# Recurrent attention with two feed-forward stages: r and k of tiles 5 to 23 turned in 32 by 32 blocks on VectorE

## The edit

From tile 5 (`TURN`) on, r and k are loaded a second time, in blocks: 32 tokens on 32 partitions, and in the row four blocks of 32 tokens, each with 32 (or the last 16) of a head's 48 columns. VectorE's `transpose`, which turns each 32 by 32 block by itself, then writes `rT` or `kT` at once, and a second VectorE operation multiplies by the powers of w in place. TensorE's transposes, ScalarE's two copies and `scale_r` end for these tiles; `scale_k` stays, for the updates. The blocks take two times 16 transfers a tile, on SyncE's queue, into buffers that exist once each. `powers` gets a place of its own; to make room, `above` has one buffer instead of two.

```diff
+QT = P // HALF
+TURN = B + 1
+    r_b, k_b = (a.rearrange("b (q two) (n a t) d -> b n two t q a d", two=2, a=QT, t=HALF) for a in (r, k))
-    above = here("above", [P, 2, CT])
+    above = here("above", [P, CT])
+    powers = here("powers", [P, NPAIR, P])
+    k_blk = here("k_blk", [P, NPAIR, QT, HALF])
+    r_blk = again("r_blk", [P, NPAIR, QT, HALF], FP32, sc_at - 4 * H * DP * 4)
@@ sync
-                wait(sp, "r_scaled", it - 2 * B)
+                wait(sp, "r_scaled", min(it - B, TURN - 1) - B)
+        def load_blocks(it):
+            n, b = it // B, it % B
+            for j, (dst, src) in enumerate(((r_blk, r_b), (k_blk, k_b))):
+                if it == TURN:
+                    sp.wait_ge(blanked, 2)
+                else:
+                    wait(sp, ("r_turned", "k_turned")[j], it - 1 - TURN)
+                for s in range(4):
+                    low, high = ((0, HALF), (HALF, D))[s % 2]
+                    for pr in range(NPAIR):
+                        sp.dma_start(dst[s * HALF:(s + 1) * HALF, pr, :, 0:high - low],
+                                     src[b, n, s // 2][:, pr, :, low:high]).then_inc(blk_loaded[j], 16)
         load_v(7)
+        load_blocks(TURN)
         for it in range(2 * B, NTILE):
             load_rk(it)
             load_v(it)
+            load_blocks(it - 2)
+        load_blocks(NTILE - 2)
+        load_blocks(NTILE - 1)
@@ gpsimd
+        def blank_blocks():
+            pool.memset(k_blk[:, :, :, :], 0.0).then_inc(blanked, 1)
+            wait(pool, "rt_done", TURN - 1)
+            pool.memset(r_blk[:, :, :, :], 0.0).then_inc(blanked, 1)
@@ scalar
-                if attn and f % 4 == 2 and it + 1 < NTILE:
+                if attn and f % 4 == 2 and it + 1 < TURN:
                     turned_k(it + 1)
-                wait(act, "g_sum", c, f - 1)
-                raises(act.activation(above[:, f % 2], h_ps[f % 2][:, :], ACT.Relu, bias=minus_one[:, :]), "over")
+                wait(act, "g_sum", c, f)
+                raises(act.activation(above[:, :], h_ps[f % 2][:, :], ACT.Relu, bias=minus_one[:, :]), "over")
...
-                    if it + 1 < NTILE:
+                    if it + 1 < TURN:
                         turned_r(it + 1)
@@ vector
+        def turn_k(it):
+            dve.wait_ge(blk_loaded[1], (it - TURN + 1) * 256)
+            wait(dve, "sc_done", it - 1)
+            raises(dve.transpose(set_a.kT[:, :], k_blk[:, :, :, :].rearrange("p q a t -> p (q a t)")), "k_turned")
+            wait(dve, "k_turned", it - TURN)
+            raises(dve.tensor_tensor(over_pairs(set_a.kT), over_pairs(set_a.kT), powers[:, :, ::-1], ALU.mult), "kt_sb")
+        def turn_r(it):
+            dve.wait_ge(blk_loaded[0], (it - TURN + 1) * 256)
+            wait(dve, "y_done", it - 1)
+            raises(dve.transpose(set_a.rT[:, :], r_blk[:, :, :, :].rearrange("p q a t -> p (q a t)")), "r_turned")
+            wait(dve, "r_turned", it - TURN)
+            raises(dve.tensor_tensor(over_pairs(set_a.rT), over_pairs(set_a.rT), powers[:, :, :], ALU.mult), "rt_sb")
...
+                if attn and f % 4 == 0 and it >= TURN:
+                    turn_r(it)
...
-                    if it + 1 < NTILE:
+                    if it + 1 < TURN:
                         scale_r(it + 1)
+                if attn and f % 4 == 2 and TURN <= it + 1 < NTILE:
+                    turn_k(it + 1)
```

More of the change, by code:

```diff
@@ L186, in stage_ab @@
     mid = here("mid", [P, NM, CT])
-    above = here("above", [P, 2, CT])
+    above = here("above", [P, CT])
+    xbuf_at = used[0]
     xbuf = here("xbuf", [P, KD, CT])
@@ L196, in stage_ab @@
     attn_at = used[0]
-    tab_r, tab_k = here("tab_r", [P, H, D]), here("tab_k", [P, H, D])
+    tab_r, tab_k = again("tab_r", [P, H, D], FP32, xbuf_at + CT * 4), here("tab_k", [P, H, D])
+    powers = here("powers", [P, NPAIR, P])
+    k_blk = here("k_blk", [P, NPAIR, QT, HALF])
     u_rep = here("u_rep", [P, H, D])
@@ L245, in stage_ab @@
     e_sb, e_sq = xsq[0:E, 1, 0:HD], xsq[0:E, 2, 0:HD]
-    powers = xbuf[:, 0, :].rearrange("p (q t) -> p q t", q=NPAIR)
     flip = xsq[:, 0, 0:P]
@@ L262, in stage_ab @@
     v_loaded = [sem(f"v_loaded{i}") for i in range(B)]
+    blk_loaded = [sem("r_blk_loaded"), sem("k_blk_loaded")]
+    blanked = sem("blk_blanked")
     xT_stored = sem("xT_stored")
@@ L266, in stage_ab @@
     S = {n: sem(n) for n in ("scaled", "ru_done", "ruk_done", "q_ready", "vz_done", "diag_done", "rt_done", "kt_done", "rt_sb", "kt_sb",
-                             "k_scaled", "r_scaled", "sc_done", "masked", "diag_act", "u_done", "y_done", "halved", "summed", "stated", "x_hi", "x_lo", "h_done",
+                             "k_scaled", "r_scaled", "r_turned", "k_turned", "sc_done", "masked", "diag_act", "u_done", "y_done", "halved", "summed", "stated", "x_hi", "x_lo", "h_done",
                              "clamped", "over", "squared", "g_sum", "g_hi", "g_lo", "g_used", "x_ready", "x_out",
@@ L319, in half_y @@
         return a_ps[half][:, 0:KD * HT].rearrange("p (k t) -> p k t", k=KD)
-    def logits_through(eng, it, slot):
-        wait(eng, "l_out", it // B - (2 if it % B >= slot else 3))
     LAST = NTILE - B
@@ L512, in gpsimd @@
                 clear_halves()
+            if it == TURN:
+                blank_blocks()
             rest_of_v(it, vz[:, it % 2])
@@ L719, in scale_k, with over_pairs @@
             wait(dve, "u_done", 1 if it == B else it - 1)
-            wait(dve, "kt_done", 1 if it == B else it - 1)
+            wait(dve, "kt_done", 1 if it == B else min(it, TURN) - 1)
             raises(dve.tensor_tensor(a.ks[:, :, 0:D], rkv[:, it % B, 1], tab_k[:, :, :], ALU.mult), "scaled")
+        def over_pairs(t):
+            return t[:, :].rearrange("p (q t) -> p q t", q=NPAIR)
+        def turn_k(it):
[10 more added lines that the diff above has]
+            raises(dve.tensor_tensor(over_pairs(set_a.rT), over_pairs(set_a.rT), powers[:, :, :], ALU.mult), "rt_sb")
         def scaled_turned(it):
@@ L908, in vector @@
                 wait(dve, "squared", c, f + 1)
-                raises(dve.tensor_tensor(mid[:, at % NM], mid[:, at % NM], above[:, f % 2], ALU.add), "g_sum")
+                raises(dve.tensor_tensor(mid[:, at % NM], mid[:, at % NM], above[:, :], ALU.add), "g_sum")
                 if attn and f % 4 == 1:
@@ L965, in turn_k @@
             wait(pe, "kt_sb", it - 1)
-            logits_through(pe, it, 3)
-            if it == 2 * B + 1:
-                pe.wait_ge(e_step, 2 + NORM_STEPS + 6)
             turn_to(it, 1)
@@ L1104, in make_logits @@
             wait(pe, "l_out", c - 1)
-            if c < NC - 2:
-                wait(pe, "rt_sb", (c + 2) * B + 2)
+            if c == 0:
+                pe.wait_ge(e_step, 2 + NORM_STEPS + 6)
             for kk in range(KD):
@@ L1157, in emb_turn @@
             pe.wait_ge(e_step, 2 + NORM_STEPS + 4)
-            wait(pe, "rt_sb", 2 * B)
+            wait(pe, "rt_sb", TURN - 1)
             for kk in range(KD):
@@ L1278, in stage_general @@
     y_seg, own_y = sb("y_seg", [P, SEG, DQ]), sb("own_y_seg", [P, SEG, DQ])
-    sb = region(a.mid_at, (5 + KD) * CT * 4)
+    sb = region(a.mid_at, (4 + KD) * CT * 4)
     st, kv, weighed = sb("state_q", [P, DQ, D]), sb("kv", [P, DQ, D]), sb("weighed", [P, DQ, D])
@@ L1559, in sb @@
         at[0] += (n + 31) // 32 * 32
-        assert at[0] <= a.mid_at + 5 * CT * 4
+        assert at[0] <= a.mid_at + 4 * CT * 4
         return t
```

## The program it belongs to

```python
# attention with decay: B, H, S, D = 4, 8, 768, 48
for t in range(S):
    kt, vt, rt = (k[:, :, t], v[:, :, t], r[:, :, t])
    cur = np.einsum('bhd,bhe->bhde', u[None] * kt, vt)
    y[:, :, t] = np.einsum('bhd,bhde->bhe', rt, state + cur)
    state = w[None, :, :, None] * state + np.einsum('bhd,bhe->bhde', kt, vt)
x = y.transpose(0, 2, 1, 3).reshape(3072, 384)
# first feed-forward: 384 -> 2048 -> 384
h = x @ w_in
g = np.where(h >= 1, h, np.where(h <= -1, 0.0, (h + 1) ** 2 / 4.0))
x = g @ w_out
# second: each token goes to the expert (of 8) with the largest cosine to its embedding
expert_idx = np.argmax(logits, axis=1)
for e in range(8):
    mask = expert_idx == e
    out[mask] = gate_w[mask, None] * (np.maximum(x[mask] @ w1[e], 0.0) @ w2[e])
```

## The kernel as it stood

| | before |
|---|---|
| three runs | 725.4, 725.86, 726.21 us; median 725.86 us |
| the profiled execution | 725.35 us; its span 723.6 us, granted TensorE clock 0.999 |
| busy share, TensorE / VectorE / ScalarE / GpSimd | 97% / 57% / 43% / 14% |
| 114 to 194 us (second chunk), of 80 us | TensorE 80.00, VectorE 54.01, ScalarE 38.63 us |
| chain that ended last | 85% TensorE; L948 (the transposes) 2% |
| VectorE, one operation of 128x512 | L890 691 ns, L877 760 ns, L909 748 ns |
| SyncE, issue to landing | `win_raw` (64 KB) 3.1 us; `rkv<-in_k` (192 KB) 4.1 us |

### Profiler output for the unedited kernel

One profiled execution on the slowest core, in us unless ns is written; L12 is line 12 of the kernel. 1 busy time (PEld: TensorE's weight loads), 2 busy tenths in 40 slices (PEclk: granted clock), 3 DMA queues, 4 the chain that ended last, 5 costly groups with the idle time before them and its releaser, 6 DMA issues.

```text
span 723.6 us, 16588 instructions
## 1 busy us (share of the span) xinstructions
PE 704.8 (97%) x6835; PEld 592.8 (82%) x6836; DVE 415.4 (57%) x776; ACT 309.8 (43%) x560; POOL 104.5 (14%) x153
## 2 busy tenths in 40 slices
PE   5999999999999999999999999999999999999997
PEld 5778778888888888888888888888789899898986
DVE  6979887756667676656666654566363232323222
ACT  4567664544454444544454445556522111112120
POOL 7410022222111222221112200000330000000000
PEclk9999999999999999999999999999999999999999
DMA  9885121111121101211010000321302020202111
GB/s 159 198 214 122 34 56 42 38 35 34 34 78 34 25 11 34 78 35 34 12 46 2 3 1 1 132 88 45 135 1 88 1 87 1 88 0 87 38 48 47
DMA packets 88338, 40.67 MB, mean 56 GB/s; under 512 B 77112, under 2 KB 84928, under 8 KB 88256
## 3 DMA queue, kind: packets, MB, share of 16 engines
q1 hardware_dynamic: 86400, 34.61, 19.7%
q10 hardware_dynamic: 1856, 4.93, 1.9%
HBM read 30.10 MB, written 9.44 MB: 55 GB/s over the span
## 4 chain that ended last, share of the span: by engine, by line
PE 85%; DVE 5%; SPq 3%; ACT 2%; issue 2%; DMA 1%; ACTq 0%; DVEq 0%
PE x_ps L1175 25%; PE h_ps L1193 23%; PE a_ps L1871 14%; PE h_ps L1885 7%; PE x_ps L1885 7%; PE l_ps L948 2%; PE a_ps L1051 1%; PE a_ps L1011 1%; DVE mid L909 1%; PE a_ps L1025 1%; PE a_ps L1069 1%; DMA wout_raw<-in_moe_w_out 1%; PE a_ps L1062 1%; SPq L399 1%; ACT mid L634 1%
## 5 line engine op out<-in xcount | busy, mean ns | idle before, releaser
L1175 PE MATMUL x_ps<-g_p,wout_hi 128*128 128x512 f32 x576 | 182.8, 398 | 0.7 <-issue 0.7
L1193 PE MATMUL h_ps<-x0T,win_hi 128*128 128x512 f32 x576 | 178.3, 391 | 0.7 <-DVE x0T L788 0.7
L1193 PEld LDWEIGHTS h_ps<-x0T,win_hi 128*128 128x128 f32 x576 | 107.5, 188 | 23.5 <-DVE x0T L788 0.9
L1175 PEld LDWEIGHTS x_ps<-g_p,wout_hi 128*128 128x128 f32 x576 | 104.6, 188 | 22.5 <-issue 1.4
L633 ACT ACTIVATE above<-h_ps,minus_one 128x512 f32<-128x512 f32 x96 | 66.0, 687 | 113.7 <-DVE mid L890 112.5
L1175 PE MATMUL x_ps<-g_p,wout_lo 128*128 128x512 f32 x288 | 112.6, 391 | 0.0
L1193 PE MATMUL h_ps<-x0T,win_lo 128*128 128x512 f32 x288 | 112.2, 390 | 0.0
L890 DVE TENSOR_SCALAR mid<-h_ps 128x512 f32<-128x512 f32 x96 | 66.3, 691 | 78.4 <-PE h_ps L1193 78.1
L1871 PE MATMUL a_ps<-x0T,w_p 128*128 128x512 f32 x432 | 107.6, 395 | 0.9 <-issue 0.9
L2014 DVE SCALAR_TENSOR_TENSOR g_p<-a_ps,g_p 128x512 fp32r<-128x512 f32 x48 | 33.2, 692 | 130.0 <-ACT g_p L1798 126.7
L909 DVE TENSOR_TENSOR mid<-mid,above 128x512 f32<-128x512 f32 x96 | 71.8, 748 | 59.6 <-ACT mid L634 59.4
(11 more groups left out here) (254 smaller groups left out, 688.1 us busy)
## 6 DMA issues: line engine op xcount, KB each, us to landing
xr<-xT_scratch SPq DMA_DIRECT2D x8, 768.0 KB, 5.0
rkv<-in_v SPq DMA_DIRECT2D x24, 192.0 KB, 3.7
xT_scratch<-xbuf ACTq DMA_DIRECT2D x6, 768.0 KB, 4.6
out<-acc SPq DMA_DIRECT2D x12, 384.0 KB, 2.7
rkv<-in_r SPq DMA_DIRECT2D x20, 192.0 KB, 3.8
rkv<-in_k SPq DMA_DIRECT2D x20, 192.0 KB, 4.1
win_raw<-in_moe_w_in SPq DMA_DIRECT2D x48, 64.0 KB, 3.1
wout_raw<-in_moe_w_out SPq DMA_DIRECT2D x4, 768.0 KB, 6.7
```

The source lines that it names most:

```text
L1175: last = pe.matmul(x_ps[kk][:, :], (wout_hi, wout_lo)[a][:, f, cols], g_p[:, at % NG, b], start=(f == 0 and n == 0), stop=(f == NF1 - 1 an ...
L1193: last = pe.matmul(h_ps[f % 2][:, :], (win_hi, win_lo)[a][:, f // QF, kk, cols], x0T[:, c % 2, b, kk], start=(kk == 0 and n == 0), stop=(k ...
```

## On the chip

The edit cost 20.6% of the run time.

| | before | after |
|---|---|---|
| median | 725.63 us (4 runs) | 875.36 us (4 runs, 874.31 to 876.98) |
| ratio | | 1.2065, 95% interval 1.2044 to 1.2086 |
| span, granted TensorE clock | 723.6 us, 0.999 | 873.3 us, 0.924 |
| busy: TensorE / VectorE / ScalarE, us | 704.8 / 415.4 / 309.8 | 734.7 / 454.5 / 290.5 |
| first chunk's x stored at | 123.8 us | 174.7 us |

The kernel is 21% slower. The stores of x to `xT_scratch`, one a chunk, mark the stages: the first is 50.9 us late, the four chunks behind it take 428.1 us instead of 328.5, and the rest takes 0.7 us less. The second feed-forward is all in that rest: its first matmuls (L1871) start at 509.0 us in the kernel before, and not at 435.

A forecast was written before the change was run, and what follows sets the result against it. TensorE, busy 97% of the span, bounds the kernel before; a 28.7 us issue loop replaces the 20.9 us tile, adding 177 to 725.9 for 903, or 834 at 0.46 us an issue; 880 taken, 8 in 10 between 740 and 930.

The forecast's parts named there:

- The price of an issue: On SyncE's queue: one price per transfer, 0.575 us each, so 32 block transfers a tile take 18.4 us.
- The landing and the work of the loop: After k's issues: about 2.5 us for the last landing, then about 8 of VectorE and ScalarE work to r's next turn.
- The turn on VectorE: In each changed tile: VectorE's four new operations fall into its idle time.
- The start and the sum: First blocks, behind the weights, land near 75 us; eighteen loops bring k's last turn to about 590, the sum to 903.
- its three terms: Per loop: 18.4 us of issue, about 2.5 for the last landing, about 8 of VectorE and ScalarE work.
- the 834 us of an issue at 0.46 us: Whole kernel: lower sum if each SyncE issue takes 0.46 us, as transfers of 8 to 16 KB may issue faster.
- The way to the other side: Small transfers under 0.3 us on SyncE let the loop fit the tile; kernel about 703 us; chance of faster 0.22.

## Afterwards

### Why the prediction was right: a loop of issue and turn, not the work of any engine

**The cause.** The change makes SyncE issue 32 block transfers a tile at about 0.54 us each, and ties them into a loop: r's blocks may be loaded once VectorE has turned the r of the tile before, k's blocks are issued behind them, and VectorE stops in order until k's blocks land. The loop measured 27.7 us, where a tile had taken about 20.5. With the same transfers and only k's issued ahead of r's the kernel took 736.1 us instead of 875.4; with a quarter of the pieces in the same 32 transfers it took 867.2; without the transfers of the 18 later tiles, all of VectorE's new work in place, 745.2. The rest of the loss is the start, where tile 5's blocks stand behind the weights: with k's blocks first and blocks from tile 8 on, past the weights, the kernel took 714.1 us. The single buffer of `above`, which the change also brought, is in all of these kernels and costs little: the last one ends its first chunk at 125.6 us, the kernel before at 123.8.

**The price of an issue: right.** It was read from transfers of 64 and 192 KB as one of 0.575 us for each transfer, whatever its size. Over the first seven loops of the changed kernel sixteen block transfers took 7.5 to 10.1 us and 8.6 in the mean, 0.54 each, so the guess that smaller ones may be cheaper held only by a little. The "whatever its size" is not exact either: in the kernel with larger block transfers four of them (80 or 96 KB each) took 1.75 us once and 3.58 another time.

**The landing and the work of the loop: right.** 2.5 us had been taken for the last landing; the median is 1.8. The Trainium skill, in "DMA: Bandwidth & Descriptors", section "Anatomy of one DMA", gives about 2 us of fixed cost to a transfer on GpSimd's path, most of it the wait for the last write's receipt; this trace, on SyncE's path, is in line with that with 1.8 us for 8 or 16 KB. From the end of the issues to the next turn of r 8 us of VectorE and ScalarE work had been estimated; 27.7 less twice 8.6 of issues less 1.8 leaves 8.7.

**The turn on VectorE: right.** It was to fit beside VectorE's other work. The transpose takes 0.70 to 0.71 us for 128x512, and the multiplication behind it 0.69 for k and 0.76 (median) for r. The Trainium skill, in "Vector Engine (DVE) Microarchitecture Reference", section 3.8, has the transposing front end sustain one element per cycle per lane; the trace is in line with that, as the transpose takes within 0.02 us of k's multiplication of the same size. With strided operands it took 1.09 us, and even that left the time as it was (714.1 us against 714.1, in kernels that differ in the transfers too).

**The start and the sum: right in the main, the nearness of 880 in part luck.** Tile 5's blocks were expected at about 75 us and k was turned at 69.6; the last turn of k was put at 590 us and came at 568.5. The sum was 903 us, 28 too high, and 21 of these are the last turn. The loop had been put at 28.7 us (its three terms add up to 28.9) and measured 27.7: the issues were 1.2 us too long, the landing 0.7 too long, the work 0.7 too short. Eighteen loops make 18 us of that, and the start was 5 us too late. Most of the rest is that what follows the last turn of k takes 304.8 us instead of 310.1. The figure given, 880, is not this sum but a choice between it and the 834 us of an issue at 0.46 us. With the measured 0.54 the same working gives about 887, so that 880 came within 4.6 us of the measured 875.4 is in part luck.

**The way to the other side: right in its mechanism, wrong in its size.** It said that with issues under 0.3 us there is no loop, VectorE's new operations fall into its idle time and the kernel takes 703 us (702 by its own terms), 24 us being the transposes' 1.26 us a tile for 19 tiles. No kernel here issued at that price, but the loop could be taken away in two other ways, by issuing k's blocks first and by fewer, larger transfers. The best such kernels take 713 to 714 us, with blocks from tile 8 on. In the one with k's blocks first the chunks behind the first save 13.4 us for 16 tiles, 0.84 us a tile and not 1.26. A sum of busy times had been read as time on the path: the eight transposes overlap their neighbours at both ends, and from the last matmul ahead of them to the first behind them a tile takes 2.76 us with the transposes and 1.92 without, which is 0.84 as well. And from tile 5 on the first chunk loses 24 us even without the loop (x stored at 148.1 instead of 123.8), a cost that this way left out. With 8 instead of 32 transfers a tile, tile 5's issued earlier, that loss is 12.1 us and the kernel is level with the one before, 724.3 us.

**Not in the prediction: the granted clock.** It is 0.90 from 200 to 420 us, where it was 1.00. After a stall of 5.33 us two matmuls took 1.22 us that take 0.61 to 0.63 in the run before it, which is the lower of the clock's two levels, 1.2 instead of 2.4 GHz. Some of this lies on the path. The chain that ended last, from 175 to 284 us of the changed kernel, holds these groups of nine matmuls, of which the middle one is at full clock (start us, us):

```profile
214.47 3.99 PE x_ps L1223 x9
218.46 2.09 PE h_ps L1241 x9
269.24 3.92 PE h_ps L1241 x9
```

From 60 to 603 us there are nine such groups of 3.9 to 4.2 us, against 2.04 to 2.27 us in the kernel before. Their excess adds up to 16 to 18 us, an estimate from these rows of the clock's part in the 150 us lost; no run took it apart. It is about 0.9 us a loop in the steady chunks, inside the 8.7 us of work, which would then have been a little under the 8 estimated. The clock is no rival to the loop: it fell with the stalls that the loop makes, and with k's blocks first it is 1.00 in the same window.

### What to carry to other kernels

Count the transfers, not their bytes, when a load is split into pieces: each took its queue's engine about half a microsecond here, so 32 a tile were 17 us, and a tile of 20 us has room for them only if nothing waits at both of their ends. Where single buffers tie an issue to a consumer, draw the loop (freed, issued, landed, used, freed again) and add it up, then put first into the queue what is freed first and needed first: one line's order was worth 139 us here. And let a new load begin where the queue is empty: with k's blocks first, the change from tile 8 on, behind the weights' load, made the kernel 1.6% faster, where from tile 5 on it stayed slower by 1.4%. Price work that is taken off an engine from the starts of its neighbours, with and without it, not from its busy time: 0.84 us a tile here, not 1.26.

### What the runs showed of the hardware that was not expected

An issue of 32 pieces of 64 or 128 bytes holds SyncE about as long as one of 128 such pieces: sixteen took 7.5 and 9.4 us against 8.3 and 9.5. The block transpose keeps 0.70 us only for dense operands; with 32 of every 48 columns read and every fourth column written it takes 1.09 us. And one late load costs more than its own wait. With the blocks of tile 5 alone loaded, TensorE stood for 24.8 us in the first chunk, and the chunk ended 32.4 us later; 7.2 us of the difference are further waits of TensorE for `sum_t`, `rT` and `g_p`, which VectorE makes.
